# Feature-major r and k loaded through ScalarE's queue, token rows through SyncE's

### Which function is being tuned?

```python
# r, k, v: (4, 8, 768, 48); w, u: (8, 48)
for t in range(S):
    cur = einsum('bhd,bhe->bhde', u * k[:, :, t], v[:, :, t])
    y[:, :, t] = einsum('bhd,bhde->bhe', r[:, :, t], state + cur)
    state = w * state + einsum('bhd,bhe->bhde', k[:, :, t], v[:, :, t])
x = y.transpose(0, 2, 1, 3).reshape(3072, 384)
logits = x @ w_gate + modality_bias[modality_id]       # 8 experts
e = argmax(logits)
x = softmax(logits)[e] * (relu(x @ w1[e]) @ w2[e])     # 384 -> 1024 -> 384
h = maximum(maximum(x @ m1, x @ m2), x @ m3)           # 384 -> 768
out = h @ w_out
```

### What was edited?

The two feature-major loads of a tile are issued by ScalarE, those of the first six tiles at the start of its program and the others after its copy of a tile's output. With them goes the wait for the zeroed `rkT`. SyncE issues the token rows alone, with its other waits kept.

```diff
@@ sync: load(b, c, i)
-                if isinstance(i, int) and i < RING:
-                    sp.wait_ge(zeros_set[i // 2], 1)
                 wait_from_first(sp, yT_done, i - RING + 1)
...
-                for n in range(2):
-                    src = rk_turned[bass.ds(i * 2 + n, 1), :, :].rearrange("a d n -> (a d) n")
-                    sp.dma_start(rkT[DP * n:DP * n + D, c].rearrange("p w a t -> p (w a t)"), src).then_inc(rkT_in[c], 16)
                 src = rkv[bass.ds(i * P, P), :]
                 sp.dma_start(rkv_sb[:, c, :], src).then_inc(rkv_in[c], 16)
@@ scalar
+            def load_turned(c, i):
+
+                if isinstance(i, int) and i < RING:
+                    act.wait_ge(zeros_set[i // 2], 1)
+                wait_from_first(act, yT_done, i - RING + 1)
+                act.nop(nofuse=True)
+                for n in range(2):
+                    src = rk_turned[bass.ds(i * 2 + n, 1), :, :].rearrange("a d n -> (a d) n")
+                    act.dma_start(rkT[DP * n:DP * n + D, c].rearrange("p w a t -> p (w a t)"), src).then_inc(rkT_in[c], 16)
+
+            for i in range(RING):
+                load_turned(i, i)
             act.wait_ge(decay_tr, 1)
...
                 copy_yT(i, c)
+                if not (static and i + RING >= NT):
+                    load_turned(c, i + RING)
                 if not (static and i < 1):
                     store_x(i - 1, c - 1)
                     copy_part(i - 1, c - 1)
```

### What does the profiler show before the change?

The page is one execution under the profiler, slowest core; times in us unless marked ns, Lnnn a source line. Parts: engine busy times, 40 slices in busy tenths (PEclk is TensorE's granted clock), DMA queues, the critical chain, the costliest instruction groups (busy, mean ns, idle before and its releaser), DMA issues.

```text
span 730.3 us, 14846 instructions
## 1 busy us (share of the span) xinstructions
PE 666.4 (91%) x4632; PEld 580.6 (80%) x4633; DVE 294.5 (40%) x557; ACT 238.8 (33%) x525; POOL 289.5 (40%) x393
## 2 busy tenths in 40 slices
PE   1879999118999999999999999999999999999998
PEld 1758777006999999889999888888988988988987
DVE  7889998877333222633233123112122032032020
ACT  2756775305223332633332132122122121121221
POOL 8975883613322222223334134234233233342320
PEclk9989999557999999999999999999999999999999
DMA  7988993525322222442322101011001010101101
GB/s 187 290 243 224 286 292 120 176 88 168 123 66 59 60 65 63 142 129 66 77 66 72 32 12 33 22 44 28 28 33 33 32 32 22 43 22 22 44 1 43
DMA packets 31733, 65.47 MB, mean 90 GB/s; under 512 B 8544, under 2 KB 20448, under 8 KB 31680
## 3 DMA queue, kind: packets, MB, share of 16 engines
q1 hardware_dynamic: 17472, 36.82, 17.7%
q0 software_dynamic: 5568, 14.58, 7.0%
q10 hardware_dynamic: 8640, 13.40, 5.7%
HBM read 48.64 MB, written 16.15 MB: 89 GB/s over the span
## 4 chain that ended last, share of the span: by engine, by line
PE 87%; DVE 6%; issue 3%; DMA 2%; SPq 1%; POOL 1%; ACT 0%; ACTq 0%; DVEq 0%; POOLq 0%
PE ps L1391 70%; PE ps L1277 4%; PE ps L1307 3%; PE ps L1419 3%; PE ps L1317 1%; PE ps L1302 1%; PE ps L1382 1%; PE ps L1438 1%; DMA rkv_sb<-in_rkv 1%; PE ps L1287 1%; DVE aT L947 1%; PE ps L1337 1%; PE ps L1324 1%; DVE totp L1053 1%; DVE ob L1105 0%
## 5 line engine op out<-in xcount | busy, mean ns | idle before, releaser
L1237 DVE TENSOR_TENSOR max<-ps,max 128x512 f32<-128x512 f32 x36 | 24.9, 691 | 174.9 <-PE ps L1391 172.0
L678 POOL TENSOR_TENSOR h2l<-max,h2h 128x512 fp32r<-128x512 f32 x36 | 46.4, 1292 | 98.8 <-ACT h2h L859 98.7
L1391 PE MATMUL ps<-w2h,hTh 128*128 x208 | 70.1, 337 | 0.0
L1391 PE MATMUL ps<-w2h,hTl 128*128 x208 | 69.8, 336 | 0.0
L1391 PE MATMUL ps<-w2l,hTh 128*128 x208 | 69.6, 335 | 0.0
L802 ACT ACTIVATE hTh<-ps 128x512 fp32r<-128x512 f32 x52 | 28.3, 596 | 123.9 <-PE ps L1419 69.8
L1391 PE MATMUL ps<-w1h,xTh 128*128 (+1 forms) x156 | 64.6, 414 | 2.9 <-ACT xTh L759 2.3
L1391 PE MATMUL ps<-y0h,minw_hi 128*128 128x512 f32 x162 | 65.1, 402 | 0.0
L1391 PE MATMUL ps<-y0h,minw_lo 128*128 128x512 f32 x162 | 64.2, 396 | 0.0
L1391 PE MATMUL ps<-y1h,minw_hi 128*128 128x512 f32 x162 | 63.9, 394 | 0.0
L1391 PE MATMUL ps<-y0l,minw_hi 128*128 128x512 f32 x162 | 63.3, 391 | 0.0
(11 more groups left out here) (217 smaller groups left out, 1402.0 us busy)
## 6 DMA issues: line engine op xcount, KB each, us to landing
rkv_sb<-in_rkv SPq DMA_DIRECT2D x24, 576.0 KB, 7.8
rkT<-in_rk_turned SPq DMA_DIRECT2D x48, 192.0 KB, 5.0
y_rows<-y_sb ACTq DMA_DIRECT2D x25, 192.5 KB, 2.8
x_rows<-y_sb ACTq DMA_DIRECT2D x24, 192.0 KB, 6.6
stage<-in_w SPq DMA_DIRECT2D x9, 512.0 KB, 5.1
stage<-in_w SPq DMA_DIRECT2D x6, 576.0 KB, 4.0
m_raw<-in_m_in ACTq DMA_DIRECT2D x9, 384.0 KB, 3.9
y_rows<-masks SPq DMA_DIRECT2D x8, 192.5 KB, 5.0
```

The costliest lines, as they stand in the source:

```text
L678: pool.tensor_tensor(h2l[:, f, :], max2[:, f % 2, :], h2h[:, f, :].bitcast(F32), ALU.subtract).then_inc(h2lo, 1)
L1237: dve.tensor_tensor(max1[:, f % 2, :], ps[:, MB + 3 * (f % 2) + 1, :], max0[:, f % 2, :], ALU.max).then_inc(m1_done, 1)
L1391: last = pe.matmul(out_ap, a(k), b(k), start=(k == 0 and n == 0), stop=(k == chunks - 1 and n == 2))
```

### How long did it take before?

| what | before |
|---|---|
| time, median of 3 runs (range) | 734.06 us (732.12 to 735.16) |
| the profiled execution | 732.08 us |
| its span | 730.3 us |
| TensorE busy in the span | 666.4 us (91%) |
| VectorE, ScalarE, GpSimd busy | 294.5, 238.8, 289.5 us |
| mean granted TensorE clock | 0.967 of full speed |
| 65 to 85 us: TensorE, VectorE, ScalarE busy | 20.00, 19.43, 14.90 of 20 us |
| 65 to 85 us: DMA engines' busy share, rate | 0.96, 276 GB/s |

### What did the forecast say?

Attention was taken to be paced by TensorE's in-order program and VectorE's masks, with DMA engines nearly full. 734.06 us less 1 (start) and 0.6 (mask waits), plus 0.5 (x stores queued behind loads), gave about 733 us, range 728 to 738.

### What happened to the run time?

Run time went up by 0.92%.

| what | before | after |
|---|---|---|
| time, median (range) | 733.98 us (732.12 to 735.16, 4 runs) | 740.40 us (738.73 to 741.92, 4 runs) |
| ratio, 95% interval | | 1.0092 (1.0069 to 1.0116) |
| span of the profiled execution | 730.3 us | 737.0 us |

The change made the kernel 6.4 us slower. The time lay outside the predicted range, and on the other side of the old time.

The account below looks back on a forecast made before the run.

Parts of the forecast that it names:

- The start can gain ... about 1 us stays: Kernel start: of the 2.12 us SyncE's first feature-major load took to issue behind the constants, about 1 us is saved.
- the pick of the first expert and not to loads: Steady part: TensorE's longest mask wait, 5.4 of 6.6 us, was blamed on choosing the first expert, so not counted as recoverable.
- Rows no longer wait for the zeroing of rkT: Kernel start: token row loads are freed from waiting for zeroed rkT; part of the start's estimated gain of about 1 us.
- Perhaps half: Steady part: of TensorE's remaining 1.2 us of mask waits, about half comes back, entered as 0.6 us gained.
- mostly fit: ScalarE, each tile: two added load issues, 0.84 us, mostly fit ahead of its 1.33 us wait for VectorE's x tile.
- The strongest way to slower: Attention tiles: late x stores hold VectorE 0.6 us in some sixteen tiles, 10 us in all, ending near 744 us.

### Why was the prediction wrong?

- **The main cause.** The change made the kernel 6.4 us slower because of its first 28 us. The modality ids, 24 KB in 8-byte pieces, stand in SyncE's queue ahead of the token rows. Before, no other queue had large loads in flight, and they landed after 3.9 us. With the feature-major loads started at 3.2 us on ScalarE's queue, the DMA engines moved the packets of both queues side by side (from 8 to 12 us 990 small ones of SyncE's queue and 192 of ScalarE's, which filled 89.8% of the engines), and the ids landed after 11.6 us. The rows behind them waited: the second tile's rows landed at 24.25 us instead of 16.19, the first mask began at 26.89 us instead of 19.69, and 5.81 us of this were left when the routing began.
- **How it was shown.** With only the first six tiles' feature-major loads on ScalarE's queue the kernel took 739.33 us; with only those back on SyncE's queue it took 734.64 us, against 734.09 us before. With the modality load issued first, ahead of ScalarE's loads, both large streams ran together from the start, the ids landed after 3.7 us, the first mask began at 19.81 us and the kernel took 735.59 us. With ScalarE's loads held until the small constants had landed, the ids landed after 3.8 us, the first mask began at 21.66 us and the kernel took 736.82 us. So the main cost is not the sharing of bandwidth between rows and feature-major tiles, but the small load that stood ahead of the rows.
- **The step that failed: "The start can gain ... about 1 us stays".** The 2.12 us in which SyncE's first load issue was held behind the constants I read as a delay that a second queue goes around. The row loads did not go around anything: they stayed in the constants' queue, and the second queue made that queue slower (the first issue took 3.80 us). It was the ids that held the issue: with their load on ScalarE's queue the first row load was issued in 0.43 us. I let the shared engines cost half of the gain and gave the constants ahead of the rows no price at all. The term should have been +7.2 us at the first mask, of which the tiles and the pick of the first expert swallowed 1.4 us.
- **The 5.4 us put down to "the pick of the first expert and not to loads".** Misread: TensorE's longest wait for a mask was the one for the first mask, and this mask could begin only when the second tile's rows had landed and GpSimd and VectorE had worked through them. The row that I set aside was the one that the change made longer, from 5.4 to 12.9 us.
- **"Rows no longer wait for the zeroing of rkT".** True, and worth nothing here: the first row load's issue ended at 8.04 us, held by the queue ahead of it, against 7.35 us before with the wait for the zeroed memory.
- **"Perhaps half" of TensorE's other 1.2 us of waits for masks comes back in the steady part.** These waits fell to 0.2 us, but the time did not follow: from the pick of the first expert to the last tile it was 68.99 us before and 68.92 us after. The Trainium skill, "DMA: Bandwidth & Descriptors", section "Issuing engines are not separate DMA queues", says that issuing from several engines saves only the time of issue; here too the steady rate was not better (284 GB/s before and 273 after, from 65 to 110 us).
- **The new issues "mostly fit" on ScalarE.** Right for this kernel, since the steady part got no longer. ScalarE's wait for VectorE's x tile shrank less than the 26.6 and 21.0 us from 20 to 130 us suggest, as that window cuts off the end of the delayed stage: over the whole stage it was 28.6 and 25.9 us, in 21 waits each.
- **The strongest way to slower, late x stores that hold VectorE for 10 us, near 744 us.** The time went that way, but not by this road: VectorE's wait for x stores was 1.0 us in one wait, against 0.8 us in two.

### What carries over to other kernels?

Before a stream of large loads goes to a second queue, look at what stands in the first queue at that moment. Here a load of many tiny pieces that landed after 3.9 us without large loads on another queue took 11.6 us beside them, and everything behind it in its own queue waited as well. Issued before any large load was in flight it landed after 3.7 us; to issue it behind the first loads that the critical path needs is another way, which no run here tried. The second queue brought no bandwidth where the engines were full (284 GB/s before, 273 after), so its gain has to be found in issue time or in order, and its price in the order too.

### What did the runs show that I had not expected?

The DMA engines' rate differed with what was in flight. In the run that held the feature-major loads back, the stretch from 8 to 12 us was nearly rows alone, and it moved 400 GB/s, where the mix of both loads moved 280 GB/s before and 278 GB/s with the modality load first. The DMA view of that run, 8 to 12 us:

```profile
DMA packets 382, 1.60 MB, mean 400 GB/s; under 512 B 32, under 2 KB 32, under 8 KB 382
...
q1 hardware_dynamic: 358, 1.50, 95.4%
q10 hardware_dynamic: 24, 0.10, 6.3%
```

TensorE's clock did not take the same course in every execution. Before, TensorE sat idle for 4.54 us at the pick of the first expert, and the score products behind it took 2.08 us at a granted clock of 0.50 (the lower level, 1.2 GHz); those of the next tile took 1.09 us at the full clock. With the start put back on SyncE's queue TensorE sat idle for only 3.00 us there, yet the clock stayed low for a second tile (2.01 us), and the next tile's scores began at 65.65 us instead of 61.50, though they had begun at 51.68 and 51.52 us after the pick; the granted clock from 50 to 65 us was 0.55, against 0.80 before. What decides this no run here shows. That kernel's ten runs lie between 732.24 and 738.66 us; the slowest had the lowest mean granted clock, 0.958, but another of 737.16 us had 0.968, so the clock is at most a part of the spread. At 21 us, too, the score products took 2.08 us, and there the profile shows a granted clock of 1.00; that stays unexplained.
